# Gate logits with the gates stationary, in four column quarters of the array, then joined by a constant

**Profiler page.** How to read it: one execution, slowest core, us unless ns; L and a number is a source line. 1 busy time by engine, 2 the same in 40 slices (tenths; PEclk the granted TensorE clock), 3 DMA queues, 4 the chain that set the end, 5 groups by cost and what they waited for, 6 DMA issues and landing times.

```text
span 839.1 us, 13702 instructions
## 1 busy us (share of the span) xinstructions
PE 791.8 (94%) x4674; PEld 677.9 (81%) x4675; DVE 518.0 (62%) x1093; ACT 416.0 (50%) x991; POOL 303.0 (36%) x235
## 2 busy tenths in 40 slices
PE   3789999999999999999999999939999999999995
PEld 3578888888888888888898899837888888888883
DVE  4856665567555765576557334366676767767752
ACT  5578876656765676567666554523113223123000
POOL 4358743324332433343323221624325053253100
PEclk9999999999999999999999999959999999999998
DMA  9851111112110211021101200419363635634110
GB/s 321 278 172 41 36 36 36 35 35 74 35 35 24 83 38 36 18 73 36 36 17 40 101 0 1 139 63 334 130 206 102 230 113 189 223 113 163 51 38 25
DMA packets 33460, 78.78 MB, mean 94 GB/s; under 512 B 3744, under 2 KB 4544, under 8 KB 33408
## 3 DMA queue, kind: packets, MB, share of 16 engines
q1 hardware_dynamic: 18064, 36.38, 13.6%
q10 hardware_dynamic: 12224, 31.46, 10.8%
q0 software_dynamic: 3120, 10.26, 3.1%
HBM read 65.71 MB, written 12.37 MB: 93 GB/s over the span
## 4 chain that ended last, share of the span: by engine, by line
PE 88%; ACT 4%; DVE 3%; issue 2%; DMA 1%; POOL 1%; SPq 0%; DVEq 0%; POOLq 0%; ACTq 0%
PE acc L403 23%; PE ps_h L388 23%; PE ps_h L513 14%; PE acc L532 14%; PE ps_s L354 3%; PE acc L521 2%; PE misc L372 2%; PE ps_s L365 2%; PE misc L421 2%; PE misc L502 1%; ACT ps_s L620 1%; PE misc L414 1%; ACT ps_h L620 1%; DMA mask_sb<-in_masks 1%; ACT u_sb L635 1%
## 5 line engine op out<-in xcount | busy, mean ns | idle before, releaser
L1045 POOL TENSOR_TENSOR g_lo<-u_sb,g_hi 128x384 fp32r<-128x384 f32 x96 | 97.0, 1010 | 293.9 <-DVE g_hi L784 293.7
L388 PE MATMUL ps_h<-xT_hi,w_hi 128*128 128x384 f32 x384 | 133.9, 349 | 1.3 <-DVE xT_lo L767 1.3
L388 PE MATMUL ps_h<-xT_lo,w_hi 128*128 128x384 f32 x384 | 130.2, 339 | 0.0
L388 PE MATMUL ps_h<-xT_hi,w_lo 128*128 128x384 f32 x384 | 130.1, 339 | 0.0
L631 ACT ACTIVATE u_sb<-u_sb 128x384 f32<-128x384 f32 x96 | 50.3, 524 | 155.4 <-DVE u_sb L773 155.4
L403 PE MATMUL acc<-w_hi,g_hi 128*128 128x512 f32 x288 | 119.7, 416 | 2.0 <-ACT rows L646 1.1
L403 PE MATMUL acc<-w_lo,g_hi 128*128 128x512 f32 x288 | 113.1, 393 | 0.0
L403 PE MATMUL acc<-w_hi,g_lo 128*128 128x512 f32 x288 | 112.8, 392 | 0.0
L773 DVE TENSOR_SCALAR u_sb<-ps_h 128x384 f32<-128x384 f32 x96 | 53.5, 557 | 93.3 <-PE ps_h L388 93.3
L1083 POOL TENSOR_TENSOR w_lo<-stage,w_hi 128x1024 f32 (+1 forms) x32 | 75.7, 2395 | 34.7 <-ACT w_hi L581 25.0
L581 ACT ACTIVATE w_hi<-stage 128x1024 f32 (+1 forms) x32 | 31.6, 1048 | 109.0 <-issue 91.1
(11 more groups left out here) (166 smaller groups left out, 1638.5 us busy)
## 6 DMA issues: line engine op xcount, KB each, us to landing
stage<-in_w ACTq DMA_DIRECT2D x32, 512.0 KB, 4.9
stage<-in_pack SPq DMA_DIRECT2D x44, 352.0 KB, 2.9
stage_w<-in_w ACTq DMA_DIRECT2D x28, 512.0 KB, 4.1
x_row<-dispatched_x SPq DMA_DIRECT2D x22, 258.0 KB
w_loaded<-in_w_in SPq DMA_DIRECT2D x8, 512.0 KB, 7.5
w_loaded<-in_w_out SPq DMA_DIRECT2D x8, 512.0 KB, 5.0
dispatched_x<-x2T SPq DMA_DIRECT2D x8, 258.0 KB, 5.4
stage_w<-in_w SPq DMA_DIRECT2D x4, 512.0 KB, 6.6
```

The costliest lines, as they stand in the source:

```text
L388: mm = pe.matmul(ps_h[f % 2][:, 0:CHUNK], w[:, o:o + P], x[:, c % 2, k, :], start=(k == 0 and w is w_hi and x is xT_hi), stop=(k == KD - 1 ...
L1045: nc.gpsimd.tensor_tensor(g_lo[:, n % RING, :], u_sb[:, n % RING, :], g_hi[:, n % RING, :].bitcast(F32), ALU.subtract).then_inc(g_lo_done, 1)
```

**Timings so far.**

| what | value |
|---|---|
| median of 3 executions | 841.52 us (841.03 to 845.32) |
| the profiled execution: span | 839.1 us |
| TensorE matmul busy | 791.8 us (94%) |
| VectorE busy | 518.0 us (62%) |
| ScalarE busy | 416.0 us (50%) |
| GpSimd busy | 303.0 us (36%) |
| TensorE's share of the chain that ended last | 88% |
| logits (L421) in that chain, bank `misc` | 2% |

**Computes.**

```python
x = np.ascontiguousarray(attn_out.transpose(0, 2, 1, 3)).reshape(B * S, H * D)   # 2304 x 512
x = _moe_ref(x=x, **moe_kwargs)          # g = h * tanh(softplus(h)), h = x @ w_in; g @ w_out
# _moe2_ref
logits = x @ w_gate
e_idx = np.argmax(logits, axis=1)
probs = softmax(logits); gate_w = probs[np.arange(N), e_idx]
eom = 1.0 / (1.0 + np.exp(-(x @ w_output_gate)))
for e in range(E):
    mask = e_idx == e
    h = np.maximum(x[mask] @ w1[e], 0.0)
    out[mask] = gate_w[mask, None] * eom[mask, e, None] * (h @ w2[e])
```

**Change tried.** The gates, widened with zeros from 16 to 32 columns, become the stationary operand, and x2T streams. Each of the four blocks of 128 features uses another quarter of the array's columns and writes its partial product to another 32 partitions of the bank. VectorE copies the 128 x 384 partial products to SBUF (over the first block of x2T). A second product per tile, with these parts stationary and a constant 128 x 16 selector moving, adds the four parts and puts tokens on partitions. The join is at step 12 and the ranks move to step 14, the scatter to step 15. In the routing of the last chunk the parts of tiles 0 and 1 come before the turn of tile 2, and the join comes behind.

```diff
-LOGITS_AT, RANKS_AT = 10, 12
+LOGITS_AT, JOIN_AT, RANKS_AT = 10, 12, 14
+GE = 32
...
-        gate_sb = sb("gate_sb", [P, KD, 2 * NE], F32, phase1)
+        gate_sb = sb("gate_sb", [P, KD, GE], F32, phase1)
+        sel_sb = sb("sel_sb", [P, 2 * NE], F32, phase1)
...
+        partsT = x2T[:, 0, :]
...
-            def gate_logits(c, bank, tiles=range(NT)):
-                for t in tiles:
-                    pe.wait_ge(x2T_ready, NT * c + t + 1)
-                    for k in range(KD):
-                        mm = pe.matmul(bank[:, t * 2 * NE:(t + 1) * 2 * NE], x2T[:, k, t * P:(t + 1) * P],
-                                       gate_sb[:, k, :], start=(k == 0), stop=(k == KD - 1))
-                if t == NT - 1:
-                    mm.then_inc(logits_full, 1)
+            def gate_parts(c, bank, t0, t1):
+
+                pe.wait_ge(x2T_ready, NT * c + t1)
+                for k in range(KD):
+                    mm = pe.matmul(bank[k * GE:(k + 1) * GE, t0 * P:t1 * P], gate_sb[:, k, :], x2T[:, k, t0 * P:t1 * P],
+                                   start=True, stop=True, skip_group_check=True)
+                if t1 == NT:
+                    mm.then_inc(parts_full, 1)
+
+            def join_parts(c, bank):
+                pe.wait_ge(parts_copied, c + 1)
+                for t in range(NT):
+                    mm = pe.matmul(bank[:, t * 2 * NE:(t + 1) * 2 * NE], partsT[:, t * P:(t + 1) * P], sel_sb[:, :],
+                                   start=True, stop=True)
+                mm.then_inc(logits_full, 1)
...
                 if c > 0 and (st - 1 == LOGITS_AT or st - 2 == LOGITS_AT):
+                    pe.wait_ge(parts_copied, c)
+                if c > 0 and (st - 1 == JOIN_AT or st - 2 == JOIN_AT):
                     pe.wait_ge(logits_read, c)
                 if c > 0 and (st - 1 == RANKS_AT or st - 2 == RANKS_AT):
                     pe.wait_ge(ranks_read, c)
...
                         elif st == LOGITS_AT:
-                            gate_logits(c - 1, misc)
+                            gate_parts(c - 1, misc, 0, NT)
+                        elif st == JOIN_AT:
+                            join_parts(c - 1, misc)
                         else:
                             ranks(c - 1, misc)
...
             turn_rows(last, 0, spare[0])
             turn_rows(last, 1, spare[1])
             pe.wait_ge(g_done, NCHUNK * NF)
-            gate_logits(last, ps_h[0], [0])
+            gate_parts(last, ps_h[1], 0, 2)
             turn_rows(last, 2, spare[2])
-            gate_logits(last, ps_h[0], [1, 2])
+            gate_parts(last, ps_h[1], 2, NT)
+            join_parts(last, ps_h[0])
             ranks(last, ps_h[1])
...
             def copy_x2T(c, t, bank):
+                if c > 0:
+                    act.wait_ge(logits_full, c)
                 act.wait_ge(rows_turned, NT * c + t + 1)
...
+            def copy_parts(c, bank):
+                dve.wait_ge(parts_full, c + 1)
+                nc.vector.tensor_copy(partsT, bank[:, 0:CHUNK]).then_inc(parts_copied, 1)
...
                     if c > 0 and st == LOGITS_AT:
+                        copy_parts(c - 1, misc)
+                    if c > 0 and st == JOIN_AT:
                         find_top(c - 1, misc)
-                    if c > 0 and st == LOGITS_AT + 1:
+                    if c > 0 and st == JOIN_AT + 1:
                         for part in range(3):
                             choose(c - 1, part)
...
+            copy_parts(last, ps_h[1])
             find_top(last, ps_h[0])
...
-    a['gates'] = np.concatenate([inputs['moe2_w_gate'], inputs['moe2_w_output_gate']], axis=1)
+    a['gates'] = np.concatenate([inputs['moe2_w_gate'], inputs['moe2_w_output_gate'], np.zeros((D, GE - 2 * NE), np.float32)], axis=1)
+    a['sel'] = np.tile(np.eye(GE, 2 * NE, dtype=np.float32), (P // GE, 1))
```

More of the change, by code:

```diff
@@ L73, in mask_of, with build @@
     return FIRST if (kind, g) in ((0, 0), (1, 2)) else INNER
-def build(nc, pack, masks, eye, tri, small, gates, w_in, w_out, w1, w2, out):
+def build(nc, pack, masks, eye, tri, small, gates, sel, w_in, w_out, w1, w2, out):
     xs = nc.dram_tensor("dispatched_x", [NE * CAP, ROW], F32).ap()
@@ L193, in build @@
         x2T_ready = sem("x2T_ready")
+        parts_full = sem("parts_full")
+        parts_copied = sem("parts_copied")
         logits_full = sem("logits_full")
@@ L294, in _ @@
             sp.dma_start(gate_sb[:, :, :], gates.rearrange("(k p) e -> p k e", p=P)).then_inc(consts_in, 16)
+            sp.dma_start(sel_sb[:, :], sel).then_inc(consts_in, 16)
             for g in range(AHEAD):
@@ L454, in round_ @@
                             scores(G + 1)
-                    if c > 0 and (st in TURN_AT or st in (LOGITS_AT, RANKS_AT)):
+                    if c > 0 and (st in TURN_AT or st in (LOGITS_AT, JOIN_AT, RANKS_AT)):
                         misc_free(c, st)
@@ L479, in _ @@
                     turn_probs(G)
-            pe.wait_ge(consts_in, 16 * 3)
+            pe.wait_ge(consts_in, 16 * 4)
             for c in range(NCHUNK):
@@ L907, in _ @@
             normalise(NG)
-            dve.wait_ge(consts_in, 16 * 3)
+            dve.wait_ge(consts_in, 16 * 4)
             nc.vector.tensor_copy(ids[:, :], smalls[:, 2 * NT * NE:2 * NT * NE + NT]).then_inc(zeroed, 1)
@@ L914, in _ @@
             for t, bank in enumerate(spare_banks):
+                dve.wait_ge(logits_full, last)
                 dve.wait_ge(rows_turned, NT * last + t + 1)
@@ L1113, in _ @@
                 expert_tiles(e, False)
-_INS = ['pack', 'masks', 'eye', 'tri', 'small', 'gates', 'w_in', 'w_out', 'w1', 'w2']
+_INS = ['pack', 'masks', 'eye', 'tri', 'small', 'gates', 'sel', 'w_in', 'w_out', 'w1', 'w2']
 def _layouts(np, q, k, v):
```

**Outcome.** Change in run time: +0.28%.

The changed kernel took 845.02 us (median of 22 runs, 842.7 to 846.21), the kernel before on the same chips 842.52 us (22 runs, 839.98 to 845.32). The ratio is 1.0028, 95% interval 1.0019 to 1.0037: slower by 0.3%, where a gain of about 1 us was forecast. The profiled execution spans 842.8 us, against 839.1.

What follows compares the result with a forecast made beforehand. The prediction took TensorE to bound the kernel where the change acts, matmuls busy for 94% of the span. It saved 2.7 us in five chunks and lost 1.8 us at the last, net about 1 us: 840.5 us, range 836.5 to 845.

Steps and rivals of the forecast that it cites:

- TensorE bounds the rounds: Steady rounds: matmuls follow without a gap, so the logits' hold on TensorE counts, 2.59 us per chunk before, 2.05 after.
- The parts: Each chunk's four products of 32 columns with 384 streamed: claimed to overlap partially and cost 1.3 us.
- all side by side: Case for the four products of a chunk: quarters run fully at once and cost 0.6 us.
- The forecast 0.5 us per chunk: Logits in the rounds: 2.05 us for 2.59, saving 0.5 us in each of five chunks, 2.7 us.
- GpSimd's last subtraction: End of last round: scatter issues hold GpSimd to 538.4, the subtraction began at 537.62, so the last dense block starts 0.8 us later.
- The new chain of the last chunk: Behind the last turned tile: a copy (about 0.5 us) and the joins, for part of the old 2.83 us, cost about 1 us more.
- The step that failed: Scatter of chunk 4, behind the subtraction ending at 534.49: counted as three issues of about 1.3 us holding GpSimd to 538.4.
- The strongest way to the other side: The four quarters do not overlap: parts cost 2.3 us, each chunk loses 0.5 us, the time is 846 us.

**Why the prediction was wrong.**

The change made the kernel slower because it moved the scatter of chunk 4 two steps later, from step 13 to step 15 of the last round, behind 2 MB of weights for the first expert. The scatter took 6.7 us to land behind its last issue, and ScalarE stood 4.99 us before the copy of the last chunk's rows, which overwrites the buffer that is scattered. That took back 4.7 of the 5.1 us that the rounds gained; the rest of the loss, 4.1 us in the profiled execution, is the longer chain of the last chunk and a lower granted clock behind the wait. With the weights held back until the scatter has landed, and nothing else altered, the changed kernel took 838.73 us, 0.9955 of the kernel before, instead of 845.02 and 1.0028. With the old products and only the steps moved, the time was 852.41 us, and 843.65 with the weights held back as well, the same as the kernel before.

Point by point:

- *TensorE bounds the rounds, and the logits hold it for 2.59 us of each chunk.* Right. The products of 32 columns in four quarters and the join hold it 1.37 us, and going over to them costs a further 0.1.
- *The parts, the four products with the gates stationary, cost 1.3 us, a partial overlap.* Too much. They took 0.78 us, close to the 0.6 us that the forecast gave for all side by side. With all four blocks in one quarter the same records took 2.70 us. The forecast 0.5 us per chunk was 1.0: the rounds were 5.1 us shorter where 2.7 was forecast. This error of 2.4 us on the good side hid part of the miss on the other. The Trainium skill has this form as a recipe (TensorEngine Tiling (Array Packing), Performance Considerations: swap the stationary and the streaming operand when the streamed side is at most 32 wide, and tile the columns by four). Its overview gives up to 4 times; the traces agree, with 3.5.
- *GpSimd's last subtraction starts 0.8 us later and delays the last dense block.* Mis-sized. TensorE's wait for it was 1.02 us against 0.90: 0.1 us lost. The three issues held GpSimd 3.7 us and not 3.9, and the subtraction ahead of them began 0.65 us before the last `gemm1` ended, against 0.20 before the change.
- *The new chain of the last chunk costs 1 us.* Mis-sized. With the collision removed, the new last chunk was 1.3 us longer than the old one up to the experts' rows, and 2.6 us longer again up to the first output tile, where the granted clock rose later and fell a second time (0.50 at 570 to 572 us, against 1.00). Putting the old last chunk back took the kernel from 838.73 to 835.43 us. The clock had no term in the forecast, and what makes it rise later with the longer chain stays open.
- *The step that failed.* For the moved scatter the forecast counted only what its three issues take from GpSimd's time. It put at nothing, without a reason, when the data land and who waits for that; the profiled execution showed about 4.6 us there, of the 4.7 lost up to the copy. The row it used, one scatter of 0.96 us on GpSimd, is an issue; the transfer is not in it. What would have warned is in the timeline of the kernel before: the sync engine's weight loads at 533.68 us, four of 512 KB, right where the moved scatter was to go (the forecast itself put it behind 534.49); and in the code the wait of the row copy for the scatter, `act.wait_ge(dispatched, 16 * NT * c)`.
- *The strongest way to the other side was quarters that do not overlap.* The time did end on that side, but by another way: the quarters overlap nearly fully (0.78 us for four products, where one alone takes 0.68).

The sum, in the profiled executions: 5.1 us gained in the rounds; 4.7 lost up to the copy of the last rows; 2.0 in the last chunk's own routing; 2.1 between the first experts' rows and the first output tile. That is 3.7 us slower in all; the medians differ by 2.5. The Trainium skill states what collided (Trainium Kernel Development and Optimization, Key Constraints: transfers issued from the sync, scalar and GpSimd queues run on the same 16 DMA engines and interleave); the trace agrees, with a DMA share of 0.83 to 1.02 from 530 to 538 us.

The version that beats both kernels keeps the new logits in rounds 1 to 5, computes the last chunk in the old way and holds the weights back: 835.43 us, 0.9927 (0.9911 to 0.9944) of the kernel before. Moving the steps of the last round earlier instead of holding the weights back gave 836.5 us, which can't be told from it.

**What to carry to other kernels.**

Moving a step inside a saturated loop cost nothing here in the middle, and 4.7 us at its end: follow everything that the step starts, transfers too, into the first phase behind the loop, and look at which queue has bytes there and who waits for the landing. A product with few result columns is cheaper with the narrow side stationary, one quarter of the array for each block of the contraction, even with a copy and a join behind it, as long as other work fills the waits; where it stood alone the longer chain cost more than it saved. Judge both places apart, since one helper served both.

**What was not expected of the hardware.**

- Three scatters of 258 KB each landed 1.9 us behind their last issue with quiet queues and 6.7 us with 2 MB of weight loads issued 0.5 us ahead of them from another queue.
- An fp32 product of 128 x 32 with 384 columns took 0.68 us (two records of 0.34), and four of them in four column quarters 0.78 us together, although issued in order.
- Behind the last round, where TensorE only does short products between waits, the granted clock fell to 0.50, 1.2 GHz (0.70 at 540 to 542 us in the changed kernel, behind 3.99 us of idleness; 0.65 at 544 to 546 us in the kernel before). Without filling products it was back at 2.4 GHz 5 to 7.5 us after the first experts' rows were turned; some executions then fell again at the next wait (26.8 to 27.5 us from the turned rows to the first output tile) and some did not (24.8 to 25.0).
- Executions of one kernel differ with the granted clock: with the steps moved and the weights held back, 839.5 to 840.1 us at a mean of 0.987 in four runs, 845.3 and 845.8 us at 0.979 in two.
- Sixteen filling products in the gap raised the clock while they ran. Behind them both kernels fell to 0.50 once, as the first experts' rows were turned; one then kept the upper clock through the first output tile (24.4 us for that stretch), and the other fell a second time at 568 us (27.0 us, where it took 24.9 without them).
